# A pair's output transposed head by head in 64-row halves

## The chip, the cores and the metric

The kernel runs on one core of a Trainium2 chip. The metric is device time in microseconds, from start to end of one launch; less is better. Five engines work side by side: TensorE (matrix products and transposes, written to PSUM), VectorE, ScalarE, GpSimd, and SyncE, which here issues nearly all DMAs. They wait for one another on semaphores.

## What is computed

Attention over 4 batches of 8 heads, 576 tokens and 64 features a head, with rotary position; then a layer norm with a ReLU network of 2048 hidden features and a residual; then a gated block with a causal convolution of width 5. In short, all in float32:

```python
q, k = rotate(q), rotate(k)                       # [4, 8, 576, 64]
attn = exp(s - max(s)), s = q @ k.T / sqrt(64)
x = (attn / (sum(attn) + 1e-9)) @ v               # then [4, 576, 512]
x = x + relu(layernorm(x) * g_ln @ w_ch1) @ w_ch2
out = (sigmoid(causal_conv5(x, conv_w)) * (x @ w_val)) @ w_out
```

## The kernel before

Two parts follow each other on the core: attention, up to about 270 us, and the two dense blocks in five chunks of tokens behind it. The change touches attention alone.

**Pairs and rounds.** Two heads of one batch form a pair; there are 16. Each head has 64 features, so a pair fills the 128 partitions: head 0 in the rows 0 to 63, head 1 in 64 to 127. The 576 queries of a pair are cut in five tiles, four of 128 rows (`FULL`) and a tail of 64 (`TAIL`). The program is a loop of 17 rounds; round p does the first steps of pair p and the last ones of pair p - 1 (steps named "last ..."). Each engine goes through its own list, written out by hand: `PE_ORDER`, `ACT_ORDER` and `DVE_ORDER`. What an engine finds first in its list it does first, and it waits there if the semaphore isn't up.

**Steps of a tile.** "scores" (h, t): TensorE multiplies queries of tile t of head h with all keys, into the PSUM pair of banks `ps_scores[h]`; six products of 288 columns, three for each half of the keys, and the two halves of the rows side by side. VectorE takes the row maxima (L1173), ScalarE the exponentials with their sums (L1009, followed by a read of the accumulator, whose end gives the bank free). So scores (h, t + 1) waits for the exponentials of (h, t). "turn" t: TensorE transposes the probabilities in 64-row halves into three banks, `ps_turn[LOW]`, `[HIGH]` and `[TAILS]`; the low rows go to the first and the high rows to the second, side by side in the array (L790 to L806). ScalarE copies LOW out (L1016), VectorE HIGH (L1183) and TAILS (L1180).

**Values and tokens.** "values" (c, n): the product of transposed probabilities with v, for half c of the query columns, summed over n = 0 to 4 in `ps_out` (L825). ScalarE copies each half to `o_t` (L1022), which then holds the pair's output with features in the partitions and the 576 tokens in the columns. "last tokens" 0 transposes four blocks of 128 x 128 of it back into `ps_out` (L838), "last tokens" 1 the tail of 64 columns into columns 128 to 255 of `ps_turn[TAILS]` (L840). VectorE takes the reciprocals of the sums (L1191) and multiplies: one operation of 128 x 512 for the four tiles (L1196), one of 64 x 128 for the tail (L1200), both into a slot of `tokens_sb`. SyncE stores them to DRAM with two DMAs (L524, L527).

**What waits for the tokens.** "values" (0, 0) of the next pair writes `ps_out`, and waits until the first operation has read it. The turn of tile 3 writes the tail bank, and waits for the second one. "last tokens" 1 waits for the copy of TAILS of turn 2. On TensorE's list the two stand between turn 2, scores (0, 4) and scores (1, 4):

```python
("turn", ALL, 2), ("last tokens", 0, 0), ("scores", 0, 4), ("last tokens", 1, 0), ("scores", 1, 4),
("values", 0, 0), ("values", 0, 1),
```

**Rounds that differ.** In rounds 4 to 7 VectorE splits a piece of a weight (L1207) behind the maxima of scores (1, 4); in rounds 4 and 6 ScalarE prepares it. In rounds 14 and 15 VectorE and GpSimd also do the first statistics and scalings of the next stage. Round 16 has only last steps; TensorE goes on from it into the dense part (L898 to L900), whose first products follow the token transposes.

Of the kernel before, what the change touches and what calls it, by code (L numbers as in the profile page):

```python
# [9 lines left out]
ALU = mybir.AluOpType  # L10
# [3 lines left out]
P = 128  # L14
B, H, S, D = 4, 8, 576, 64
# [6 lines left out]
PAIRS = B * H // 2  # L22
NC = S // 2
QT = [(t * P, min(P, S - t * P)) for t in range((S + P - 1) // P)]
NQ = len(QT)
FULL = S // P
TAIL = S - FULL * P
UNITS = 2 * NQ
LOW, HIGH, TAILS = 0, 1, 2
ALL = 0  # L30
TOKENS_AFTER = 3
# [14 lines left out]
    ("scores", 0, 1), ("last values", 0, 3), ("last values", 0, 4), ("scores", 1, 1), ("turn", ALL, 0),  # L46
    ("scores", 0, 2), ("last values", 1, 0), ("last values", 1, 1), ("last values", 1, 2), ("scores", 1, 2),
    ("turn", ALL, 1), ("scores", 0, 3), ("last values", 1, 3), ("last values", 1, 4), ("scores", 1, 3),
    ("turn", ALL, 2), ("last tokens", 0, 0), ("scores", 0, 4), ("last tokens", 1, 0), ("scores", 1, 4),
    ("values", 0, 0), ("values", 0, 1),  # L50
]
ACT_ORDER = [
# [4 lines left out]
DVE_ORDER = [  # L57
    ("scores", 0, 0), ("last turn", HIGH, 3), ("scores", 1, 0), ("last turn", TAILS, 4), ("scores", 0, 1),
    ("scores", 1, 1), ("turn", HIGH, 0), ("scores", 0, 2), ("turn", TAILS, 0), ("scores", 1, 2), ("turn", HIGH, 1),
    ("turn", TAILS, 1), ("scores", 0, 3), ("scores", 1, 3), ("turn", HIGH, 2), ("turn", TAILS, 2),  # L60
    ("last tokens", 0, 0), ("scores", 0, 4), ("last tokens", 1, 0), ("scores", 1, 4), ("turn", TAILS, 3),
]

# [138 lines left out]
def program(nc, qk, v, cos, sin, ident, g_ln, w_ch1, w_ch2, w_val, conv_w, w_out, out):  # L202
# [3 lines left out]
    with ExitStack() as ctx:  # L206
# [28 lines left out]
        with ExitStack() as early:  # L235
            def tile(name, shape, dt=F32):
                return early.enter_context(nc.sbuf_tensor(name, shape, dt))
# [12 lines left out]
            v_tail = [[tile(f"v_tail{n}{h}", [P, D]) for h in range(2)] for n in range(2)]  # L250
            probs = [tile(f"probs{n}", [P, 2, S]) for n in range(2)]
            pt = tile("pt", [P, 2 * FULL + 1, S])
            o_t = tile("o_t", [P, S])
            tokens_sb = tile("tokens", [P, 2, NQ, P])
            ps_scores = [bank(f"ps_scores{h}", [P, 2, 512]) for h in range(2)]
            ps_turn = [bank(f"ps_turn{g}", [P, 512]) for g in range(3)]
# [3 lines left out]

        swapped_k = ps_scores[1][:, :, 0:NC]
        swapped_q = [ps_turn[0][:, 0:P], ps_turn[1][:, 0:S - P]]
        tail_tokens = ps_turn[TAILS][0:TAIL, P:2 * P]


        other = [spare[:, 2 * S + SLAB:3 * S + SLAB + NC],
# [211 lines left out]
        def _(sp):  # L478
# [41 lines left out]

            def store(pair):
                par = pair % 2
                sp.wait_ge(tokens_ready, 2 * pair + 1)
                sp.dma_start(x_dram[pair * S:pair * S + FULL * P, :].rearrange("(t p) n -> p t n", p=P),  # L524
                             tokens_of[par][:, 0:FULL, :]).then_inc(stored[par], 16)
                sp.wait_ge(tokens_ready, 2 * pair + 2)
                sp.dma_start(x_dram[pair * S + FULL * P:(pair + 1) * S, :],  # L527
                             tokens_of[par][0:TAIL, FULL, :]).then_inc(stored[par], 16)

# [205 lines left out]
        def _(pe):  # L735
# [91 lines left out]
                if n == FULL:  # L827
                    last_one.then_inc(out_ready, 1)

            def tokens(pair, n):  # L830


                pe.wait_ge(attn_copied, 2 * pair + 2)
                if n == 1:
                    pe.wait_ge(tails_ready, NQ * (pair + 1) + (TOKENS_AFTER if pair + 1 < PAIRS else 0))
                if n == 0:
                    for t in range(FULL):
                        last_one = pe.transpose(ps_out[:, t * P:(t + 1) * P], o_t[:, t * P:(t + 1) * P], id_sb[:, :])  # L838
                else:
                    last_one = pe.transpose(tail_tokens, o_t[:, FULL * P:S], id_sb[:, :])  # L840
                last_one.then_inc(tokens_turned, 1)

            def turn_rows(c, t):
                pe.wait_ge(normed, turned_at(c, t))
# [33 lines left out]
            for pair in range(PAIRS + 1):  # L878
                for kind, x, y in pe_steps(pair):
                    if kind == "scores":  # L880
                        scores(pair, x, y)
                    elif kind == "turn":
                        turn(pair, y)
                    elif kind == "last turn":
                        turn(pair - 1, y)
                    elif kind == "values":
                        values(pair, x, y)
                    elif kind == "last values":
                        values(pair - 1, x, y)
                    elif kind == "last tokens":  # L890
                        tokens(pair - 1, x)
                    elif kind == "next turn":
                        turn_rows(x, y)

# [250 lines left out]
        def _(dve):  # L1145
            for n in range(2):
                for h in range(2):
                    rows = slice((1 - h) * D, (2 - h) * D)
                    dve.memset(v_tail[n][h][rows, :], 0.0).then_inc(cleared_tails, 1)
            dve.memset(sums[:, :, :, :], 1.0).then_inc(cleared_sums, 1)  # L1150


# [33 lines left out]
            def tokens(pair, n):  # L1186
# [5 lines left out]
                    dve.wait_ge(inv_ready, pair + 1)  # L1192
                    at_least(dve, stored[par], 32 * (pair // 2))
                dve.wait_ge(tokens_turned, 2 * pair + n + 1)
                if n == 0:
                    dve.tensor_tensor(tokens_of[par][:, 0:FULL, :].rearrange("p t (h d) -> p t h d", h=2),  # L1196
                                      ps_out[:, :].rearrange("p (t h d) -> p t h d", h=2, d=D),
                                      inv[:, 0:FULL, :].unsqueeze(3).broadcast_to([P, FULL, 2, D]), ALU.mult).then_inc(tokens_ready, 1)
                else:
                    dve.tensor_tensor(tokens_of[par][0:TAIL, FULL, :].rearrange("p (h d) -> p h d", h=2),  # L1200
                                      tail_tokens.rearrange("p (h d) -> p h d", h=2),
                                      inv[0:TAIL, FULL, :].unsqueeze(2).broadcast_to([TAIL, 2, D]), ALU.mult).then_inc(tokens_ready, 1)

            def first_part(n, half):
                _, hi, lo, k = first_slabs[n]
# [177 lines left out]
```

## Time and profile before

| | |
|---|---|
| median of three runs | 799.05 us (798.75 to 799.05) |
| profiled execution | 797.57 us, its span 795.8 us |
| TensorE matmul busy | 772.4 us, 97% |
| TensorE weight load busy | 603.0 us, 76% |
| VectorE, ScalarE, GpSimd busy | 410.6, 310.1, 219.4 us |
| mean granted clock of TensorE | 0.991 |

The span is the time between the first and the last instruction that the hardware profiler recorded in one execution. Matrix products overlap in the array, so their busy times are a union, and "busy" is not "at its peak". In a timeline a row has a start, a duration, the engine, the line of the kernel, what is written and what is read, and in brackets how long the engine had been idle and who ended that.

### The profile page before, as it was taken

Reading aid. Unit: us, or ns where it says so; the run is one execution under the profiler, and the core shown is the slowest. Engines: PE = TensorE matmul, PEld = TensorE weight load, DVE = VectorE, ACT = ScalarE, POOL = GpSimd, SP = SyncE. Lnnn points to the kernel's source line nnn. Section 1 sums busy time; section 2 is a strip of 40 time slices with the busy share of each in tenths; the row PEclk is TensorE's granted clock in tenths of the full one; section 3 lists DMA queues with packets and bytes.
Section 4 is the critical chain, followed back from the end, with each engine's and each line's share of the span. In section 5 each row is a group of like instructions: output and inputs, shape, how many; then the busy total and the mean of one; then the engine's idle time right before and its main releaser. Section 6 shows DMA issues by size and latency. Waiting matters only on the chain.

```text
span 795.8 us, 13746 instructions
## 1 busy us (share of the span) xinstructions
PE 772.4 (97%) x5500; PEld 603.0 (76%) x5500; DVE 410.6 (52%) x751; ACT 310.1 (39%) x676; POOL 219.4 (28%) x130
## 2 busy tenths in 40 slices
PE   8999989999999999999999999999999999999996
PEld 4566666666666688888888888888888888889995
DVE  4777788777778643443623035622046440147216
ACT  3777776777777533233202123112132111132221
POOL 4999878898961000000001000000000010000002
PEclk8999999999999999999999999999999999999998
DMA  8687765577671643264002440020610030400800
GB/s 221 141 222 188 205 174 153 147 186 194 167 202 48 164 159 105 91 226 106 1 1 106 154 110 2 1 100 32 200 39 1 0 107 27 158 1 1 337 34 27
DMA packets 70735, 90.33 MB, mean 114 GB/s; under 512 B 24080, under 2 KB 52624, under 8 KB 67856
## 3 DMA queue, kind: packets, MB, share of 16 engines
q1 hardware_dynamic: 70240, 88.86, 39.0%
q8 instruction: 44, 0.72, 0.4%
q10 hardware_dynamic: 432, 0.59, 0.2%
q14 instruction: 19, 0.16, 0.1%
HBM read 62.53 MB, written 13.63 MB: 96 GB/s over the span
## 4 chain that ended last, share of the span: by engine, by line
PE 90%; DVE 6%; ACT 2%; issue 1%; DMA 1%; POOL 0%; SPq 0%; ACTq 0%; DVEq 0%; POOLq 0%
PE ps_out L825 10%; PE ps_y L899 8%; PE ps_y L898 8%; PE ps_y L900 8%; PE ps_h L899 8%; PE ps_h L898 8%; PE ps_h L900 8%; PE ps_scores L767 6%; PE ps_ring L898 4%; PE ps_ring L899 4%; PE ps_ring L900 4%; PE ps_turn L794 3%; DVE neg_max L1173 2%; PE ps_scores L769 2%; DVE w_lo L1207 1%
## 5 line engine op out<-in xcount | busy, mean ns | idle before, releaser
L1257 DVE SCALAR_TENSOR_TENSOR h_lo<-ps_h,h_hi 128x512 fp32r<-128x512 f32 (+1 forms) x80 | 51.0, 638 | 292.1 <-ACT h_hi L1064 292.1
L1064 ACT ACTIVATE h_hi<-ps_h 128x512 fp32r<-128x512 f32 (+1 forms) x80 | 44.5, 556 | 304.6 <-PE ps_h L900 304.5
L1009 ACT ACTIVATE probs<-ps_scores,neg_max 128x576 f32<-128x576 f32 (+1 forms) x160 | 118.6, 742 | 62.6 <-DVE neg_max L1173 61.1
L1173 DVE TENSOR_REDUCE neg_max<-ps_scores 128x1 f32<-128x576 f32 (+1 forms) x160 | 119.7, 751 | 44.8 <-PE ps_scores L769 36.2
L898 PE MATMUL ps_h<-normed_hi,w_hi 128*128 128x512 f32 (+1 forms) x320 | 119.7, 374 | 0.0
L899 PE MATMUL ps_h<-normed_lo,w_hi 128*128 128x512 f32 (+1 forms) x320 | 119.2, 373 | 0.0
L900 PE MATMUL ps_h<-normed_hi,w_lo 128*128 128x512 f32 (+1 forms) x320 | 119.2, 373 | 0.0
L898 PE MATMUL ps_y<-h_hi,w_hi 128*128 128x512 f32 (+1 forms) x320 | 118.9, 371 | 0.0
L900 PE MATMUL ps_y<-h_hi,w_lo 128*128 128x512 f32 (+1 forms) x320 | 118.3, 370 | 0.0
L899 PE MATMUL ps_y<-h_lo,w_hi 128*128 128x512 f32 (+1 forms) x320 | 118.3, 370 | 0.0
L689 POOL TENSOR_TENSOR rstd<-moments,eps 128x1 f32<-128x1 f32 x18 | 4.3, 240 | 401.4 <-DVE moments L1221 400.2
L767 PE MATMUL ps_scores<-moved 64*128 64x288 f32 (+1 forms) x420 | 90.0, 320 | 3.9 <-ACT probs L1009 3.9
L769 PE MATMUL ps_scores<-parts 64*128 64x288 f32 (+1 forms) x420 | 90.0, 320 | 0.0
L767 PEld LDWEIGHTS ps_scores<-moved 64*128 64x128 f32 (+1 forms) x420 | 57.1, 175 | 34.0 <-ACT probs L1009 17.3
L825 PE MATMUL ps_out<-pt,v_main 128*64 128x288 f32 x512 | 79.5, 421 | 1.1 <-ACT o_t L1022 0.6
L900 PEld LDWEIGHTS ps_h<-normed_hi,w_lo 128*128 128x128 f32 x320 | 60.2, 188 | 11.6
L899 PEld LDWEIGHTS ps_h<-normed_lo,w_hi 128*128 128x128 f32 x320 | 60.3, 188 | 11.3
L898 PEld LDWEIGHTS ps_h<-normed_hi,w_hi 128*128 128x128 f32 x320 | 60.3, 188 | 11.1
L898 PEld LDWEIGHTS ps_y<-h_hi,w_hi 128*128 128x128 f32 x320 | 60.4, 189 | 10.5
L899 PEld LDWEIGHTS ps_y<-h_lo,w_hi 128*128 128x128 f32 x320 | 60.4, 189 | 10.5
L900 PEld LDWEIGHTS ps_y<-h_hi,w_lo 128*128 128x128 f32 x320 | 60.4, 189 | 10.3
L769 PEld LDWEIGHTS ps_scores<-parts 64*128 64x128 f32 (+1 forms) x420 | 57.1, 175 | 0.0
(147 smaller groups left out, 1356.2 us busy)
## 6 DMA issues: line engine op xcount, KB each, us to landing
moved<-parts SPq DMA_DIRECT2D x28, 432.0 KB, 5.7
raw<-in_qk SPq DMA_DIRECT2D x15, 576.0 KB, 6.9
swapped<-in_qk SPq DMA_DIRECT2D x60, 144.0 KB, 5.3
spare<-in_w_ch SPq DMA_DIRECT2D x15, 512.0 KB, 3.8
v_main<-in_v SPq DMA_DIRECT2D x32, 128.0 KB, 2.4
x_scratch<-tokens SPq DMA_DIRECT2D x16, 256.0 KB, 2.4
wx_hi<-wo_hi_scratch SPq DMA_DIRECT2D x4, 1024.0 KB, 4.7
wx_lo<-wo_lo_scratch SPq DMA_DIRECT2D x4, 1024.0 KB, 8.4
```

The lines of the kernel that those rows point to most:

```text
L767: pe.matmul(ps_scores[h][0:rows, 0, 0:NC], moved[par][across, a, start:start + rows], moved[par][across, b, S:], start=opens, stop=closes)
L769: last_one = pe.matmul(ps_scores[h][0:rows, 1, 0:NC], parts[par][native, a, start:start + rows], parts[par][native, b, S + NC:], start=ope ...
L794: last_low = pe.transpose(ps_turn[LOW][:, (n - 1) * TAIL:n * TAIL], p[low, keys[n - 1]:keys[n - 1] + P], id_sb[low, low])
L825: last_one = pe.matmul(ps_out[h * D:(h + 1) * D, 0:NC], lhs, pt[:, block_, cols], start=(n == 0), stop=(n == FULL))
L898: pe.matmul(out_, w_hi, hi, start=opens, stop=False)
L899: pe.matmul(out_, w_hi, lo, start=False, stop=False)
L900: return pe.matmul(out_, w_lo, hi, start=False, stop=closes)
L1009: act.activation(p[0:rows, h, :].rearrange("p (c n) -> p c n", c=2), ps_scores[h][0:rows, :, 0:NC], ACT.Exp, bias=neg_max[0:rows, par, t, ...
L1064: act.activation(h_hi[:, f % 2, 0:CHS[c]], ps_h[f % 2][:, 0:CHS[c]], ACT.Relu).then_inc(h_hi_ready, 1)
L1173: dve.tensor_reduce(neg_max[0:rows, pair % 2, t, h:h + 1], ps_scores[h][0:rows, :, 0:NC], AX.XY, ALU.max, negate=True).then_inc(max_ready, 1)
L1207: dve.scalar_tensor_tensor(out=lo[:, half, :], in0=like(first_places[n], hi)[:, half, :], scalar=g_tile[:, k + half:k + half + 1], in1=hi[ ...
L1257: dve.scalar_tensor_tensor(out=h_lo[:, f % 2, 0:CHS[c]], in0=ps_h[f % 2][:, 0:CHS[c]], scalar=0.0, in1=h_hi[:, f % 2, 0:CHS[c]].bitcast(F3 ...
```

## The change

TensorE no longer transposes whole blocks. In one step behind scores (0, 4) it transposes `o_t` in ten pieces, for each of five tiles the 64 rows of head 0 and the 64 of head 1, each giving 128 x 64. Those of head 0 go to the columns 0 to 319 of `ps_out`, those of head 1 to the columns 128 to 447 of `ps_turn[TAILS]`. The last of each head raises `tokens_turned`. `o_t` has 640 columns now, the last 64 cleared once at the start, so that the fifth tile is a whole one. VectorE multiplies once for each head, 128 x 320, into the head's 64 columns of each tile's 128. It copies TAILS of turn 2 ahead of HIGH. The store waits for both heads, and then issues both DMAs.

```diff
--- before.py
+++ after.py
@@ -46,7 +46,7 @@
     ("scores", 0, 1), ("last values", 0, 3), ("last values", 0, 4), ("scores", 1, 1), ("turn", ALL, 0),
     ("scores", 0, 2), ("last values", 1, 0), ("last values", 1, 1), ("last values", 1, 2), ("scores", 1, 2),
     ("turn", ALL, 1), ("scores", 0, 3), ("last values", 1, 3), ("last values", 1, 4), ("scores", 1, 3),
-    ("turn", ALL, 2), ("last tokens", 0, 0), ("scores", 0, 4), ("last tokens", 1, 0), ("scores", 1, 4),
+    ("turn", ALL, 2), ("scores", 0, 4), ("last tokens", ALL, 0), ("scores", 1, 4),
     ("values", 0, 0), ("values", 0, 1),
 ]
 ACT_ORDER = [
@@ -57,7 +57,7 @@
 DVE_ORDER = [
     ("scores", 0, 0), ("last turn", HIGH, 3), ("scores", 1, 0), ("last turn", TAILS, 4), ("scores", 0, 1),
     ("scores", 1, 1), ("turn", HIGH, 0), ("scores", 0, 2), ("turn", TAILS, 0), ("scores", 1, 2), ("turn", HIGH, 1),
-    ("turn", TAILS, 1), ("scores", 0, 3), ("scores", 1, 3), ("turn", HIGH, 2), ("turn", TAILS, 2),
+    ("turn", TAILS, 1), ("scores", 0, 3), ("scores", 1, 3), ("turn", TAILS, 2), ("turn", HIGH, 2),
     ("last tokens", 0, 0), ("scores", 0, 4), ("last tokens", 1, 0), ("scores", 1, 4), ("turn", TAILS, 3),
 ]
 
@@ -250,7 +250,7 @@
             v_tail = [[tile(f"v_tail{n}{h}", [P, D]) for h in range(2)] for n in range(2)]
             probs = [tile(f"probs{n}", [P, 2, S]) for n in range(2)]
             pt = tile("pt", [P, 2 * FULL + 1, S])
-            o_t = tile("o_t", [P, S])
+            o_t = tile("o_t", [P, NQ * P])
             tokens_sb = tile("tokens", [P, 2, NQ, P])
             ps_scores = [bank(f"ps_scores{h}", [P, 2, 512]) for h in range(2)]
             ps_turn = [bank(f"ps_turn{g}", [P, 512]) for g in range(3)]
@@ -260,7 +260,7 @@
 
         swapped_k = ps_scores[1][:, :, 0:NC]
         swapped_q = [ps_turn[0][:, 0:P], ps_turn[1][:, 0:S - P]]
-        tail_tokens = ps_turn[TAILS][0:TAIL, P:2 * P]
+        turned_tokens = [ps_out[:, 0:NQ * D], ps_turn[TAILS][:, P:P + NQ * D]]
 
 
         other = [spare[:, 2 * S + SLAB:3 * S + SLAB + NC],
@@ -520,10 +520,9 @@
 
             def store(pair):
                 par = pair % 2
-                sp.wait_ge(tokens_ready, 2 * pair + 1)
+                sp.wait_ge(tokens_ready, 2 * pair + 2)
                 sp.dma_start(x_dram[pair * S:pair * S + FULL * P, :].rearrange("(t p) n -> p t n", p=P),
                              tokens_of[par][:, 0:FULL, :]).then_inc(stored[par], 16)
-                sp.wait_ge(tokens_ready, 2 * pair + 2)
                 sp.dma_start(x_dram[pair * S + FULL * P:(pair + 1) * S, :],
                              tokens_of[par][0:TAIL, FULL, :]).then_inc(stored[par], 16)
 
@@ -827,18 +826,19 @@
                 if n == FULL:
                     last_one.then_inc(out_ready, 1)
 
-            def tokens(pair, n):
+            def tokens(pair):
 
 
                 pe.wait_ge(attn_copied, 2 * pair + 2)
-                if n == 1:
-                    pe.wait_ge(tails_ready, NQ * (pair + 1) + (TOKENS_AFTER if pair + 1 < PAIRS else 0))
-                if n == 0:
-                    for t in range(FULL):
-                        last_one = pe.transpose(ps_out[:, t * P:(t + 1) * P], o_t[:, t * P:(t + 1) * P], id_sb[:, :])
-                else:
-                    last_one = pe.transpose(tail_tokens, o_t[:, FULL * P:S], id_sb[:, :])
-                last_one.then_inc(tokens_turned, 1)
+                if pair == 0:
+                    pe.wait_ge(cleared_tails, 5)
+                pe.wait_ge(tails_ready, NQ * (pair + 1) + (TOKENS_AFTER if pair + 1 < PAIRS else 0))
+                for t in range(NQ):
+                    for h in range(2):
+                        rows = slice(h * D, (h + 1) * D)
+                        last_one = pe.transpose(turned_tokens[h][:, t * D:(t + 1) * D], o_t[rows, t * P:(t + 1) * P], id_sb[rows, rows])
+                        if t == NQ - 1:
+                            last_one.then_inc(tokens_turned, 1)
 
             def turn_rows(c, t):
                 pe.wait_ge(normed, turned_at(c, t))
@@ -888,7 +888,7 @@
                     elif kind == "last values":
                         values(pair - 1, x, y)
                     elif kind == "last tokens":
-                        tokens(pair - 1, x)
+                        tokens(pair - 1)
                     elif kind == "next turn":
                         turn_rows(x, y)
 
@@ -1147,6 +1147,7 @@
                 for h in range(2):
                     rows = slice((1 - h) * D, (2 - h) * D)
                     dve.memset(v_tail[n][h][rows, :], 0.0).then_inc(cleared_tails, 1)
+            dve.memset(o_t[:, S:], 0.0).then_inc(cleared_tails, 1)
             dve.memset(sums[:, :, :, :], 1.0).then_inc(cleared_sums, 1)
 
 
@@ -1192,14 +1193,8 @@
                     dve.wait_ge(inv_ready, pair + 1)
                     at_least(dve, stored[par], 32 * (pair // 2))
                 dve.wait_ge(tokens_turned, 2 * pair + n + 1)
-                if n == 0:
-                    dve.tensor_tensor(tokens_of[par][:, 0:FULL, :].rearrange("p t (h d) -> p t h d", h=2),
-                                      ps_out[:, :].rearrange("p (t h d) -> p t h d", h=2, d=D),
-                                      inv[:, 0:FULL, :].unsqueeze(3).broadcast_to([P, FULL, 2, D]), ALU.mult).then_inc(tokens_ready, 1)
-                else:
-                    dve.tensor_tensor(tokens_of[par][0:TAIL, FULL, :].rearrange("p (h d) -> p h d", h=2),
-                                      tail_tokens.rearrange("p (h d) -> p h d", h=2),
-                                      inv[0:TAIL, FULL, :].unsqueeze(2).broadcast_to([TAIL, 2, D]), ALU.mult).then_inc(tokens_ready, 1)
+                dve.tensor_tensor(tokens_of[par][:, :, n * D:(n + 1) * D], turned_tokens[n].rearrange("p (t d) -> p t d", d=D),
+                                  inv[:, :, n:n + 1].broadcast_to([P, NQ, D]), ALU.mult).then_inc(tokens_ready, 1)
 
             def first_part(n, half):
                 _, hi, lo, k = first_slabs[n]
```

## Rows read from the trace of the kernel before

**Rows 1.** The page, section 1: busy us and share of each engine.

```profile
PE 772.4 (97%) x5500; PEld 603.0 (76%) x5500; DVE 410.6 (52%) x751; ACT 310.1 (39%) x676; POOL 219.4 (28%) x130
```

**Rows 2.** Busy by stretch, rounds 8-13: us, PE, PEld, DVE, ACT, POOL, clock, DMA.

```profile
148.00:231.00 83.00, 82.39 (x1029) 55.93 (x1028) 64.49 (x125) 63.09 (x155) 71.35 (x28) 1.00 0.71 180
```

**Rows 3.** Timeline of ScalarE, round 13: start, duration, engine, line, operation.

```profile
225.46 0.20 ACT L1009 ACTIVATION_READ_ACCUMULATOR probs<-ps_scores,neg_max 128x1 f32 x1
...
226.55 0.19 ACT L1009 ACTIVATION_READ_ACCUMULATOR probs<-ps_scores,neg_max 128x1 f32 x1
226.64 0.58 ACT L1016 COPY pt<-ps_turn 128x512 f32<-128x512 f32 x1
```

**Rows 4.** Timeline of VectorE in round 13.

```profile
225.79 0.68 DVE L1183 COPY pt<-ps_turn 128x512 f32<-128x512 f32 x1
226.39 0.28 DVE L1180 COPY pt<-ps_turn 128x128 f32<-128x128 f32 x1
226.59 0.21 DVE L1191 RECIPROCAL inv<-safe_sums 128x10 f32<-128x10 f32 x1
226.83 0.69 DVE L1196 TENSOR_TENSOR tokens<-ps_out,inv 128x512 f32<-128x512 f32 x1
...
228.10 0.27 DVE L1200 TENSOR_TENSOR tokens<-ps_turn,inv 64x128 f32<-64x128 f32 x1
228.30 0.74 DVE L1173 TENSOR_REDUCE neg_max<-ps_scores 64x1 f32<-64x576 f32 x1
229.62 0.29 DVE L1180 COPY pt<-ps_turn 128x128 f32<-128x128 f32 x1 [0.59 <-PE ps_turn L806]
```

**Rows 5.** Timeline of TensorE in round 13.

```profile
224.91 0.21 PE L790 MATMUL ps_turn<-ident,probs 64*128 64x64 f32 x1
...
225.41 0.22 PE L806 MATMUL ps_turn<-ident,probs 64*128 64x64 f32 x1
225.56 0.66 PE L838 MATMUL ps_out<-ident,o_t 128*128 128x128 f32 x4
226.15 0.34 PE L767 MATMUL ps_scores<-moved 64*64 64x288 f32 x1
...
227.02 0.34 PE L767 MATMUL ps_scores<-moved 64*64 64x288 f32 x1
...
227.20 0.29 PE L767 MATMUL ps_scores<-moved 64*64 64x288 f32 x1
...
227.34 0.29 PE L767 MATMUL ps_scores<-moved 64*64 64x288 f32 x1
...
227.66 0.46 PE L825 MATMUL ps_out<-pt,v_main 128*64 128x288 f32 x2
...
228.79 0.27 PE L790 MATMUL ps_turn<-ident,probs 64*128 64x64 f32 x1
```

**Rows 6.** Groups by shape, out of PSUM: count, busy us, mean ns, idle us.

```profile
L1334 DVE TENSOR_TENSOR spare<-ps_ring,spare 128x256 f32<-128x256 f32 x2 | 0.8, 418 | 0.0
```

**Rows 7.** Timelines of VectorE, ScalarE and TensorE in round 4, and behind it.

```profile
87.47 2.51 DVE L1207 SCALAR_TENSOR_TENSOR w_lo<-spare,g_ln,w_hi 128x512 fp32r<-128x512 f32 x1
...
91.52 0.19 ACT L1009 ACTIVATION_READ_ACCUMULATOR probs<-ps_scores,neg_max 128x1 f32 x1
...
91.77 0.40 PE L767 MATMUL ps_scores<-moved 64*128 64x288 f32 x1 [0.69 <-ACT probs L1009]
```

**Rows 8.** Timelines of ScalarE and VectorE in round 14.

```profile
241.19 0.19 ACT L1009 ACTIVATION_READ_ACCUMULATOR probs<-ps_scores,neg_max 128x1 f32 x1
...
242.14 0.69 DVE L1196 TENSOR_TENSOR tokens<-ps_out,inv 128x512 f32<-128x512 f32 x1
```

**Rows 9.** Timeline of TensorE behind round 15: turn 4 of the last pair.

```profile
262.03 0.24 PE L790 MATMUL ps_turn<-ident,probs 64*128 64x64 f32 x1 [0.28 <-ACT pt L1016]
```

**Rows 10.** Timeline of TensorE in round 16, at the end of attention.

```profile
269.51 0.66 PE L838 MATMUL ps_out<-ident,o_t 128*128 128x128 f32 x4 [0.49 <-ACT o_t L1022]
...
270.03 0.48 PE L898 MATMUL ps_h<-normed_hi,w_hi 128*128 128x512 f32 x1
```

## The prediction

> **What bounds the kernel now.** I read the shares of the page first: TensorE is busy for 772.4 of 795.8 us [rows 1]. The reader sees an engine with some 23 us of idle time in all, so a gain must come from less TensorE time, from shorter spacing, or from a gate that opens sooner. Then a table by stretch: in rounds 8 to 13 TensorE is busy for 82.39 of 83.00 us at the full granted clock while VectorE, ScalarE and GpSimd have 10 to 20 us to spare [rows 2]. The change touches the attention rounds alone, once in each. So I followed the last part of one quiet round, 13, through the timelines of three engines: what ScalarE delivers [rows 3], what VectorE does without a pause between 225.79 and 229.04 [rows 4], and when TensorE starts each step [rows 5].
>
> The reading that decides is one interval. The first value product of the new pair starts at 227.66, though the scores ahead of it, which end at 227.34 + 0.29 = 227.63, would let it start some 0.1 earlier: a step that waits for nothing starts 0.07 before such an end, as scores (0,4) does at 226.15 behind the transposes that end at 226.22 [rows 5]. It waits for the first token operation, which reads ps_out: that runs 226.83 to 227.52 [rows 4], and the product starts 0.14 later. In rounds 1 to 15 this distance is the same 0.14. TensorE looks full, yet here its start is set by VectorE.
>
> **Part 1: what TensorE can save in place.** The four full transposes and the tail transpose go, ten 64-row transposes come. Before: turn 2 starts at 224.91, the four at 225.56, scores (0,4) at 226.15, then the tail, scores (1,4) at 227.02, values at 227.66: 2.75 us from turn to values [rows 5]. The ten have the form of the turn's: its nine slots, two halves side by side, start from 224.91 to 225.41, 0.062 apart, each 0.22 long [rows 5]. Five slots are thus 0.25 + 0.22 = 0.47 us. Scores of the tail hand over to row halves after 0.32 to their last product and one more spacing of 0.14, some 0.45, and to values after 0.61 - 0.07 = 0.54. By spacing alone the steps would need about 0.55 (turn) + 0.45 + 0.3 (transposes) + 0.54 = 1.84 us, 0.9 less. But scores (0,4) needs bank ps_scores[0], given free by the exponentials that end at 225.66, and scores (1,4) those that end at 226.74 [rows 3]; TensorE follows such an end by 0.06, as at 91.77 behind 91.71 [rows 7] (225.66 is far before the old 226.15, so this gate did not show). New: scores (0,4) at 225.72, first transpose near 226.18, last one begun near 226.43 and ended at 226.65, scores (1,4) at 226.80, 0.22 earlier than before and able to hand over to values at 227.34.
>
> A rule bears against this part. A 64x128 weight load of the turn lies beside its partner of the other half, which the 0.062 spacing shows [rows 5]. The Trainium skill, page "TensorE: Matmul & The Clock Gate", section "LDWEIGHTS (loading the stationary operand)", says that a load costs by its columns and not by its rows, so ten half loads would cost twice five whole ones. By that rule with no overlap, the second rival below would be the forecast; by the row, the halves cost nothing extra.
>
> **Part 2: the DVE order and the token operations.** TAILS and HIGH of turn 2 change places; their spacings are 0.60 and 0.20 in either order [rows 4], the reciprocal still ends at 226.80 and the tail copy, which the transposes wait for, ends near 226.07 and not at 226.67. The high copy ends 0.2 later, 226.67, well before values need it. The first token operation can start as before at 226.83, since the transposes are signalled near 226.68: slack 0.12 to the reciprocal.
> The new operation, 128x320, has no row. Bounds: 128x256 took 418 ns in the same kind of operation out of PSUM [rows 6], 128x512 took 0.69 [rows 4]. The line through 0.27 (64x128) and 0.69 gives 0.27 + 192 x 1.09 ns = 0.48; from 418 ns with the same slope it is 0.49. I take 0.48.
> The Trainium skill, page "VectorE: DVE Perf Modes", section on the TRN2 errata, gives 120 cycles plus one per element from PSUM at 0.96 GHz, an estimate of 0.46 for 320 elements and 0.66 for 512, where the trace has 0.69; by it the sum below would be 0.2 to 0.4 us lower.
> So the first operation ends at 227.31, 0.21 sooner, and values start at 227.31 + 0.14 = 227.45. The other gates are open by then: scores at 227.34, the low copy ended at 227.22 [rows 3]. Gain 0.21. The second operation costs 0.48 and not 0.27, 0.21 more, so the chain operation, maximum, operation, maximum has the old length: the last maximum starts at 226.83 + 1.47 = 228.30 either way [rows 4].
> The second operation also frees the tail bank for turn 3, queued on TensorE behind the values: it ends near 228.38, opening at 228.52; TensorE arrives at 227.45 + 1.13 = 228.58 [rows 5]. Slack 0.06, no cost. The exponentials of both tails run when they did, which is 0.21 later against TensorE; VectorE waits 0.59 for turn 3 before its next copy [rows 4], which swallows it. If that cover went, 0.21 would be lost again.
>
> **Part 3: which rounds keep it.** Nine rounds like 13 (1 to 3, 8 to 13): 9 x 0.21 = 1.89 us.
> Rounds 4 to 7 carry a weight split on VectorE, 2.51 us behind the last maximum [rows 7]. There TensorE idles at the next turn and again 0.69 before scores (0,1), released by VectorE and then ScalarE; VectorE's chain has its old length, so the early values only lengthen the idle time: 0.
> Rounds 14 and 15: the exponentials come late, and scores (0,4) waits for them already: at 241.38 + 0.06 = 241.44 in round 14 [rows 8], and likewise in 15. The transposes move behind it: signalled at 241.44 + 0.45 + 0.25 + 0.22 + 0.04 = 242.40, so the first operation starts 0.26 later than 242.14 [rows 8]; values by +0.26 - 0.21 = +0.05. Round 14: +0.05, the rest hides in VectorE's wait. In round 15 the same +0.26 is passed on by the last maximum, exponentials and low copy to turn 4, which TensorE reaches 0.28 us before it may start, released by that copy [rows 9]: +0.26.
> Round 16: the transposes start at 269.51 and the first product of the next stage at 270.03 [rows 10]. Five slots take some 0.15 less (between 0.11 and 0.24): -0.15.
> The stores: the first DMA waits for the second operation, at most 1 us later. Behind it on SyncE's queue are the tail's store and the v loads for values a round away, and in round 15 the residual reads; the slots of tokens_sb are needed two rounds later. The clearing of 64 columns of o_t at the start lies ahead of the first load's arrival. Both at 0.
>
> **Sum**: -1.89 + 0.05 + 0.26 - 0.15 = -1.73 us. The profiled execution took 797.57 us (795.8 of it the span): 795.8 for its like. The median of the runs is 799.05, 1.48 above; I carry the difference over: 797.3.
>
> **The rivals.** Let x be the further delay of the first token operation beyond my figures, and d the time of a 128x320 operation. The sum moves by 15x and by 20(d - 0.482) (nine rounds once, four twice, round 14 once, round 15 twice), as long as the slacks hold.
> 1. *The halves do not lie side by side.* Then head 0's last transpose is the ninth of ten: 226.18 + 8 x 0.062 + 0.22 + 0.03 = 226.93, x = 0.10 in thirteen rounds, 0.25 in rounds 14 and 15, and 0.3 more in round 16: -1.73 + 1.3 + 0.5 + 0.3 = +0.4, so 799.4. For it: output to another bank and other operands than in the turn. Against it: the same shape ran side by side throughout [rows 5].
> 2. *The strided token operation is dear (the other side).* Two operations of full 128x512 cost, 0.69: 20 x 0.21 = 4.2, and the second one ends at 228.80, so turn 3 opens at 228.94 against 228.79 before, 9 x 0.15 = 1.35 more: -1.73 + 4.2 + 1.35 = +3.8, so 802.9. It decides from d = 0.57, where the sum is nil. For it: runs of 64 elements at a stride of 128, and a broadcast factor for each. Against it: the old operation had a broadcast factor too and took 0.69, on a line with the plain 418 ns.
> 3. *More comes through.* If the operation takes 0.42, the sum is -1.73 - 1.24 = -3.0, 796.1. It could go on to -8 only if TensorE's 0.9 came through in nine rounds, which the ends at 226.74 [rows 3] forbid.
> 4. *It does not do what it says*: the new waits on attn_copied and the tails stall TensorE after scores (0,4). Both are past by then; a stall of 0.1 in each would give x = 0.1, about 798.8.
>
> **How the numbers follow.** Forecast 0.52 (its own range 796.7 to 798.0), the first and fourth rival together 0.27, the second 0.10, the third 0.11. A measurement of this kernel can tell about 0.2%, 1.6 us, from no change, and the forecast of 1.73 lies almost on it: of its 0.52, 0.34 count as faster. With the third rival faster is 0.45; no change is 0.18 + 0.25 = 0.43; slower 0.12. The range 795.6 to 799.9 leaves out most of the second rival and the far end of the third, under 0.2.
>
> **What would show it.** Right: the first token operation lasts 0.48 and starts 0.03 after the reciprocal in the quiet rounds; values 0.14 behind its end, and 0.21 sooner after scores (1,3); a quiet round some 14.76 long and not 14.97; the rounds with a split unchanged in length; turn 4 of round 15 after 0.5 us of idle time; ten 64-row transposes in pairs, 0.062 apart. Wrong: values starting 0.14 behind nothing of VectorE (another gate took over), turn 3 waiting for the second operation, a token operation over 0.57, or transposes at single spacing.

## The result

The changed kernel takes 794.37 us, the median of 15 runs (792.95 to 797.22), against 799.05 us before (15 runs beside it, 797.26 to 804.06). The ratio is 0.9936, with a 95% interval of 0.9917 to 0.9956: 0.64% faster, some 5 us. The prediction was 797.3 us, 1.7 us faster, in a range of 795.6 to 799.9. The sign is right; the gain is three times the forecast, and the time lies below the range.

The profiled execution took 796.42 us, its span is 794.6, so it shows only 1.2 us of the 5. The page of the changed kernel, section 1:

```profile
PE 767.3 (97%) x5580; PEld 601.0 (76%) x5580; DVE 409.7 (52%) x752; ACT 310.1 (39%) x676; POOL 217.8 (27%) x130
```

TensorE has 80 more instructions and 5.1 us less busy time than in [rows 1], and VectorE as much work as before. The timeline of VectorE in a quiet round (12), from the last copy of turn 2 on; columns as in [rows 3]:

```profile
210.30 0.28 DVE L1181 COPY pt<-ps_turn 128x128 f32<-128x128 f32 x1
210.50 0.68 DVE L1184 COPY pt<-ps_turn 128x512 f32<-128x512 f32 x1
211.09 0.21 DVE L1192 RECIPROCAL inv<-safe_sums 128x10 f32<-128x10 f32 x1
211.35 0.49 DVE L1196 TENSOR_TENSOR tokens<-ps_out,inv 128x320 f32<-128x320 f32 x1
211.76 0.74 DVE L1174 TENSOR_REDUCE neg_max<-ps_scores 64x1 f32<-64x576 f32 x1
212.42 0.47 DVE L1196 TENSOR_TENSOR tokens<-ps_turn,inv 128x320 f32<-128x320 f32 x1
```

The first token operation takes 0.49 us where it took 0.69 [rows 4], and starts 0.05 behind the reciprocal. TensorE in the same round:

```profile
208.92 0.39 PE L766 MATMUL ps_scores<-moved 64*128 64x288 f32 x1
...
209.42 0.21 PE L789 MATMUL ps_turn<-ident,probs 64*128 64x64 f32 x1
...
210.22 0.35 PE L766 MATMUL ps_scores<-moved 64*64 64x288 f32 x1
...
210.72 0.24 PE L839 MATMUL ps_out<-ident,o_t 64*128 64x64 f32 x1
210.73 0.27 PE L839 MATMUL ps_turn<-ident,o_t 64*128 64x64 f32 x1
210.81 0.22 PE L839 MATMUL ps_out<-ident,o_t 64*128 64x64 f32 x1
...
211.03 0.22 PE L839 MATMUL ps_turn<-ident,o_t 64*128 64x64 f32 x1
211.30 0.34 PE L766 MATMUL ps_scores<-moved 64*64 64x288 f32 x1
...
211.99 1.19 PE L824 MATMUL ps_out<-pt,v_main 128*64 128x288 f32 x8
213.15 0.24 PE L789 MATMUL ps_turn<-ident,probs 64*128 64x64 f32 x1
```

Ten transposes in pairs, the pairs 0.06 apart, from 210.72 to 211.25. Values start 211.99 - 208.92 = 3.07 us behind scores (1,3), before 3.25 (227.66 in [rows 5] less 224.41, by the row below), and 0.15 behind the end of the first token operation, as before. Turn 3 follows values after 1.16, before after 1.13 [rows 5]. Scores (1,3) of round 13 before:

```profile
224.41 0.39 PE L767 MATMUL ps_scores<-moved 64*128 64x288 f32 x1
```

**Where the time went.** I took the first maximum of each round as a mark, and the distance to the next round's as its length (us):

| | before | after | difference | forecast |
|---|---|---|---|---|
| start to round 0 | 12.06 | 15.12 | +3.06 | 0 |
| rounds 0, 1 | 30.93 | 31.14 | +0.21 | -0.21 |
| rounds 2, 3 | 29.96 | 29.64 | -0.32 | -0.42 |
| rounds 4 to 7 (weight splits) | 67.28 | 64.37 | -2.91 | 0 |
| rounds 8 to 12 | 74.84 | 74.12 | -0.72 | -1.05 |
| round 13 | 14.98 | 15.12 | +0.14 | -0.21 |
| round 14 | 15.31 | 15.49 | +0.18 | +0.05 |
| from round 15's mark to the end | 550.40 | 549.60 | -0.80 | +0.11 |

Two lines stand out: the rounds with a weight split, and the start. Both turned out to be largely the same thing, VectorE and GpSimd in each other's way: some 0.5 of the 0.73 us a round of the one (the rest goes with the copy's earlier start), and 2.4 of the 3.06 us of the other.

**The split.** GpSimd and then VectorE in round 4 of the changed kernel:

```profile
89.03 2.63 POOL L675 TENSOR_TENSOR parts<-raw,zeros 128x1152 fp32r<-128x1152 f32 x1 [1.86 <-PE ps_scores L768]
91.74 2.96 POOL L678 TENSOR_TENSOR parts<-raw,parts 128x1152 fp32r<-128x1152 f32 x1
...
90.46 1.75 DVE L1202 SCALAR_TENSOR_TENSOR w_lo<-spare,g_ln,w_hi 128x512 fp32r<-128x512 f32 x1
92.13 0.28 DVE L1181 COPY pt<-ps_turn 128x128 f32<-128x128 f32 x1
```

and GpSimd in round 4 of the kernel before, to be laid beside the split in [rows 7]:

```profile
86.29 3.15 POOL L676 TENSOR_TENSOR parts<-raw,zeros 128x1152 fp32r<-128x1152 f32 x1 [2.31 <-PE ps_scores L769]
89.52 2.96 POOL L679 TENSOR_TENSOR parts<-raw,parts 128x1152 fp32r<-128x1152 f32 x1
```

The split took 2.51 us [rows 7] and takes 1.75. In both kernels it ends 0.55 behind GpSimd's copy into `parts`. That copy starts 0.15 behind the end of scores (1,4), which the change brings forward (from the round's first maximum to the copy 13.34 us before, 13.13 after); the split starts behind VectorE's chain, which it leaves where it was (14.52 and 14.56). So the split's start moved from 1.18 to 1.43 us behind the copy's, and the copy itself went from 3.15 to 2.63.

**The start.** VectorE's last rotation of pair 0 is one row of the groups by shape of the changed kernel:

```profile
L1168 DVE TENSOR_TENSOR tokens<-raw,swapped 128x448 f32<-128x448 f32 x1 | 3.0, 3032 | 0.0
```

It took 3.03 us from 12.16 on. GpSimd's first rotation of pair 1 had started at 12.11:

```profile
12.11 2.61 POOL L665 TENSOR_TENSOR raw<-raw,cos 128x1152 f32<-128x1152 f32 x1 [10.24 <-DMA swapped<-in_qk]
```

In the profiled execution of the kernel before the same operation took 0.62 us, from 11.34 on, and GpSimd started at 12.16, when it was over:

```profile
11.34 0.62 DVE L1167 TENSOR_TENSOR tokens<-raw,swapped 128x448 f32<-128x448 f32 x1
12.16 2.61 POOL L666 TENSOR_TENSOR raw<-raw,cos 128x1152 f32<-128x1152 f32 x1 [10.30 <-DMA swapped<-in_qk]
```

So 2.41 us of the later start are the operation's own length; it also began 0.82 later. Which of the two engines comes first differs between executions; GpSimd's start waits for a DMA in either kernel. That the 15 times of the changed kernel fall in two groups, nine from 792.95 to 794.57 and six from 796.42 to 797.22, with the profiled one in the upper, fits with it. The kernel before has such a group too, four of 15 from 803.30 to 804.06 above eleven up to 800.93; no profile shows one of these four.

### The profile page after: what moved, and what is told of

Same layout as the page of the kernel before. It is cut to its first block, busy times and chain, and to the rows that moved or that the text cites. A ratio compares the mean times of both kernels' runs of the same rounds, so it can differ in the third digit from the quotient of the medians.

```text
span 794.6 us, 13907 instructions
## 1 busy us (share of the span) xinstructions
PE 767.3 (97%) x5580; PEld 601.0 (76%) x5580; DVE 409.7 (52%) x752; ACT 310.1 (39%) x676; POOL 217.8 (27%) x130
## 4 chain that ended last, share of the span: by engine, by line
PE 83%; DVE 7%; DMA 3%; ACT 2%; POOL 2%; issue 2%; SPq 1%; ACTq 0%; DVEq 0%; POOLq 0%
PE ps_y L899 9%; PE ps_y L900 9%; PE ps_y L898 9%; PE ps_h L898 8%; PE ps_h L899 8%; PE ps_h L900 8%; PE ps_out L824 8%; PE ps_scores L766 5%; PE ps_ring L899 4%; PE ps_ring L898 4%; PE ps_ring L900 4%; DVE neg_max L1174 2%; PE ps_turn L793 2%; DMA moved<-parts 2%; PE ps_scores L768 1%
```

## The experiments

Theory P: the gain in the rounds 4 to 7 comes from the distance between the starts of GpSimd's copy and VectorE's split. Rivals: it is an accident of that execution's late start (rival S); or it is a direct effect of the other transposes and operations. To keep the start out of all comparisons, the experiments have one wait more. Times are medians, ratios against the kernel before, run beside them. Kernels 1 to 4, 5 to 8 and 9 form three groups, beside which the kernel before took 799.50, 800.37 and 799.99 us; across groups the ratios are the safer comparison. e1, e3, e5, e6 and e9 are built on the kernel before, e2, e4, e7 and e8 on the changed one.

### 1 and 2. Both kernels with the start held apart

```diff
             def prepare(pair):
                 par, before = pair % 2, prepared_by(pair - 1)
+                if pair == 1:
+                    pool.wait_ge(first_prepared, 9)
```

GpSimd's first rotation of pair 1 waits until VectorE has done all of its own.

> The kernel before, with one wait more: GpSimd's first rotation (pair 1) starts only when VectorE's first rotation is done. In the profile of after, that last VectorE operation ran beside GpSimd's first and took 3.03 us, against 0.62 us in the profile of before where it ended 0.2 us ahead. Theory P (phase between VectorE and GpSimd): the wait fixes the start at the short case, rounds 4 to 7 stay at 17.2, 16.5, 17.1, 16.5 us with a split of 2.51 us, quiet rounds at 14.97; the time is that of the kernel before's short runs, about 798, ratio 0.997 to 1.000. Rival S (the split's length is an accident of the late start of that one execution): the same here, 2.51 us, as the start is early.

> The changed kernel with the same wait. Theory P: the start is always early (first maximum near 12.2 us and not 15.1), and rounds 4 to 7 still take 16.4 and 15.8 us with a split of 1.76 us; about 793, and 4.4 us under e1 (9 quiet rounds x 0.155 + 4 x 0.72, less 0.5 at the end). Rival S: with the early start the split is 2.51 us again, rounds 4 to 7 as long as before, 1 to 1.5 us under e1.

Measured: e1 799.14 us (797.38 to 801.15, 12 runs), ratio 0.9992 (0.9971 to 1.0013); e2 793.3 us (792.57 to 794.64, 6 runs), 0.9914 (0.9887 to 0.9941). The upper group of the changed kernel's times doesn't occur, nor that of the kernel before in e1. By the medians e2 is 5.8 us below e1, 1.4 more than forecast; in the profiles it is 5.0, and 1.5 of that is the clock in one round of e1 (below). Splits: 2.50 to 2.51 us in e1, 1.75 to 1.77 in e2; rounds 4 to 7: 17.16, 16.50, 17.12, 16.47 against 16.41, 15.77, 16.41, 15.78. Rival S falls: with an early start the split is short in the changed kernel and long in the other.

The profile of e1 holds one more difference: its round 8 took 16.50 us, and not 14.95 as in the profile of the kernel before. Busy time by stretch in e1 (columns: us, PE, PEld, DVE, ACT, POOL busy, granted clock, DMA share, GB/s):

```profile
135.00:142.00 7.00, 5.73 (x65) 3.56 (x64) 6.96 (x12) 3.98 (x11) 5.29 (x2) 1.00 0.46 117
142.00:150.00 8.00, 7.89 (x86) 5.27 (x86) 4.26 (x9) 4.80 (x13) 7.92 (x4) 0.79 0.72 185
```

The mean granted clock is 0.79 in the second stretch, 3.4 us of it at 1.2 GHz in place of 2.4, behind a stretch in which TensorE idled for 1.27 of 7 us behind the split. That cost 1.5 us. The execution of the kernel before has the same idle time and no drop, so it does not always follow; of the eleven profiles, only this one shows such a drop in these rounds.

### 3 and 4. Split and copy never side by side

```diff
                 at_least(pool, scores_ready, UNITS * (pair - 1) if pair >= NATIVE + 2 else 0)
+                if 6 <= pair <= 9:
+                    pool.wait_ge(slab_lo, pair - 5)
```

GpSimd prepares the pairs 6 to 9 in the rounds 4 to 7, and `slab_lo` counts the splits.

> e1, with GpSimd's copy into parts waiting for the weight split in rounds 4 to 7, so the two never run side by side. Theory P: the split takes 0.75 us as those of the same form later in the kernel, the idle time of TensorE behind it (0.59 and 0.69) goes, rounds 4 to 7 shorten by 1.2 to 1.8 us each, some 6 us in all: 792 to 793. GpSimd gives up 1.9 us a round out of 2.3 us idle. A rival: GpSimd's later end delays the moves of q and k until they gate the next scores; then rounds 5 to 8 are longer again and the gain is under 3 us.

> e2 with the same separation. Theory P: nothing is left of the extra gain in rounds 4 to 7; e4 is below e3 by 13 x 0.155 less 0.5, 1.5 us, and not by 4.4. About 791. If the four rounds owe their gain to something other than the collision of split and GpSimd, e4 is below e3 by 4 us again.

Measured: e3 791.15 us (790.98 to 792.32, 6 runs), 0.9888 (0.9862 to 0.9915); e4 789.8 us (788.84 to 791.55, 6 runs), 0.987 (0.9843 to 0.9897). VectorE and then GpSimd in round 4 of e3:

```profile
88.01 0.73 DVE L1211 SCALAR_TENSOR_TENSOR w_lo<-spare,g_ln,w_hi 128x512 fp32r<-128x512 f32 x1
...
88.92 2.64 POOL L680 TENSOR_TENSOR parts<-raw,zeros 128x1152 fp32r<-128x1152 f32 x1 [4.41 <-DVE w_lo L1211]
91.64 2.65 POOL L683 TENSOR_TENSOR parts<-raw,parts 128x1152 fp32r<-128x1152 f32 x1
```

The split takes 0.73 us alone. GpSimd's next operation, which took 2.96 in both kernels above, takes 2.65: the collision costs it time too. This one wait on GpSimd makes e3 8.0 us faster than e1. Its rounds 4 to 7 take 15.61, 14.99, 15.61, 14.99: between the two profiles 6.05 us are gained there, as forecast, and 1.5 in round 8 by the clock drop of e1. Whether the 2 us beyond the forecast in the medians are such drops in other executions is not shown. GpSimd's later end costs nothing. And e4 is 1.35 us below e3 (1.1 in the profiles), not 5.8 as e2 below e1: without the collision all that is left of the change is its gain in quiet rounds. Its rounds 4 to 7: 15.46, 14.85, 15.47, 14.83, 0.15 less each, as the others.

### 5 and 9. More work for VectorE

Here the transposes and orders are the old ones, and only the split's start is pushed back, by one or two reciprocals of 128x10 that no other work reads (the declarations of `nudge` and `nudged` are left out here):

```diff
+                at = HALVES * n + half
+                for m in range(2):                                   # e9: range(1), and the wait is for 1 + at
+                    dve.wait_ge(nudged, 1 if at == 0 else 1 + 2 * at - 1 + m)
+                    dve.reciprocal(nudge[:, 1 - at % 2, m, :], nudge[:, at % 2, m, :]).then_inc(nudged, 1)
                 dve.wait_ge(slab_hi, HALVES * n + half + 1)
```

> e1 with more work for VectorE: two reciprocals of 128x10 into a tile that nothing reads, ahead of the weight split in rounds 4 to 7, about 0.25 us. In e1 the split starts 1.18 us behind GpSimd's copy into parts, that copy takes 3.14 us and the split 2.51; in e2 it starts 1.43 behind, and they take 2.63 and 1.76. Theory P (only the distance between the two starts matters): with 0.25 more, e5 has the split at 1.43 behind, copies of 2.63, splits of 1.76, and rounds 4 to 7 shorter by 0.5 us each although VectorE does more: 2 us under e1. Rival (the gain of e2 in these rounds is TensorE's earlier scores or other transposes, and not the distance): copies and splits as in e1, or shifted, and the rounds 0 to 0.25 us longer than in e1.

> e5 with one reciprocal in place of two, so the split starts about 1.28 us behind GpSimd's copy (1.18 in e1, 1.38 in e5). If the copy of 3.14 us belongs to a split that starts before some point between them, and all else follows from its end, there are two outcomes: a copy of 2.63 and a split of 3.18 - 1.28 = 1.90, the rounds 0.5 us shorter than in e1 and as long as in e5; or a copy of 3.14 and a split of 2.41, the rounds as long as in e1. Theory P allows no value between.

Measured: e5 796.61 us (795.88 to 796.83, 9 runs), 0.9944 (0.9925 to 0.9963); e9 796.8 us (796.18 to 797.49, 10 runs), 0.9955 (0.9935 to 0.9976); e1 had 799.14 and 0.9992. VectorE and then GpSimd in round 4 of e5:

```profile
87.45 0.27 DVE L1214 RECIPROCAL nudge<-nudge 128x10 f32<-128x10 f32 x2
87.65 1.80 DVE L1216 SCALAR_TENSOR_TENSOR w_lo<-spare,g_ln,w_hi 128x512 fp32r<-128x512 f32 x1
...
86.27 2.64 POOL L680 TENSOR_TENSOR parts<-raw,zeros 128x1152 fp32r<-128x1152 f32 x1 [2.31 <-PE ps_scores L773]
```

The kernel does more and takes 2.5 us less than e1 by the medians, 3.8 by the ratios; rounds 4 to 7 of the profiles give 2.0 of it. The profiles also differ by the 1.5 of e1's round 8, in favour of e5, and from round 15's mark on by 1.2 the other way (1.4 in e9), in the dense blocks; why these take longer there is open. Rounds 4 to 7 are 16.62, 15.99, 16.63, 16.00, each 0.5 below e1, by the 0.51 that the copy no longer loses. With one reciprocal the splits start 1.30 behind the copy and take 1.88 to 1.89, and the rounds are those of e5. Over all kernels:

| split starts behind the copy | copy | split | in |
|---|---|---|---|
| 1.18 us | 3.14 | 2.51 | before, e1 |
| 1.30 | 2.64 | 1.88 | e9 |
| 1.38 | 2.64 | 1.81 | e5 |
| 1.43 | 2.63 | 1.76 | after, e2 |
| 1.47 | 2.63 | 1.70 | order alone (6) |
| 1.70 | 2.63 | 1.49 | HIGH first (7) |
| not side by side | 2.64 | 0.73 | e3, e4 |

Every split ends 0.55 behind its copy. From 1.30 on the copy keeps its length; at 1.18 it loses 0.51 and the split with it. The Trainium skill, page "SBUF — State Buffer", section "Who interferes with whom", says that a VectorE instruction with two SBUF inputs contends with a GpSimd instruction that reads SBUF, through a shared read interface, and that one of the two is blocked until the other is done. The split has two such inputs, the copy reads SBUF, and the rows agree as far as the split, 0.73 alone, ends 0.55 behind the copy's end wherever it starts. They do not agree in that the copy, first to start, loses 0.51 at 1.18; here the measurement decides, and what makes the difference between 1.18 and 1.30 is open.

### 6. The order of the change alone

```diff
-    ("turn", ALL, 2), ("last tokens", 0, 0), ("scores", 0, 4), ("last tokens", 1, 0), ("scores", 1, 4),
+    ("turn", ALL, 2), ("scores", 0, 4), ("last tokens", 0, 0), ("last tokens", 1, 0), ("scores", 1, 4),
...
-    ... ("turn", HIGH, 2), ("turn", TAILS, 2),
+    ... ("turn", TAILS, 2), ("turn", HIGH, 2),
```

> e1 with the order of the change alone: both token steps of TensorE behind scores (0,4), TAILS of turn 2 copied ahead of HIGH, but whole 128x128 transposes and the operations of 128x512 and 64x128. If the gain in quiet rounds is the first token operation's shorter time (0.49 against 0.69), this has none: transposes from about 226.26 on round 13's scale, signalled near 226.9, operation of 0.69, values 0.1 us later than before; quiet rounds 14.97 to 15.10 and not 14.82. If the order alone brings it, quiet rounds of 14.8. Rounds 4 to 7 depend on where the split falls against GpSimd's copy: scores (1,4) is not earlier, so 2.51 us splits, or 1.76 if the first operation is late by 0.1 us or more.

Measured: 798.23 us (797.87 to 799.07, 12 runs), 0.9978 (0.9962 to 0.9995). Quiet rounds take 15.20 us, 0.22 more than in e1, above my 15.10. VectorE in a quiet round (12), and the value product behind it:

```profile
211.38 0.21 DVE L1193 RECIPROCAL inv<-safe_sums 128x10 f32<-128x10 f32 x1
211.83 0.69 DVE L1198 TENSOR_TENSOR tokens<-ps_out,inv 128x512 f32<-128x512 f32 x1 [0.24 <-PE ps_turn L842]
...
212.66 1.19 PE L827 MATMUL ps_out<-pt,v_main 128*64 128x288 f32 x8 [0.33 <-DVE tokens L1198]
```

VectorE waits 0.24 us for the whole transposes behind scores (0,4), the operation has its 0.69, and values start 0.14 behind it. So the order alone loses in quiet rounds, and it is the faster transposes that keep the operation on time, and its size that brings the gain. By the medians e6 is still 0.9 us below e1, which the intervals don't tell from nothing: the later chain puts the split 1.47 behind the copy, and rounds 4 to 7, 16.55, 15.92, 16.57 and 15.95, give back 2.3 us.

### 7. The VectorE copies in the old order

```diff
-    ... ("turn", TAILS, 2), ("turn", HIGH, 2),
+    ... ("turn", HIGH, 2), ("turn", TAILS, 2),
```

> e2 with the swap of the two VectorE copies undone: HIGH of turn 2 ahead of TAILS. The transposes wait for TAILS, which ends 0.60 us later: they start near 226.82 on the scale of round 13, and scores (1,4), the first token operation and values follow by 0.4 to 0.5 us. Quiet rounds of 15.2 to 15.3, longer than in the kernel before (14.97): about 5 us over e2. If the swap is of no account, as e2.

Measured: 800.87 us (799.58 to 802.10, 12 runs), 1.0002 (0.9986 to 1.0019). Quiet rounds take 15.43 us, 0.6 more than in e2 and above the forecast of 15.2 to 15.3. TensorE's transposes in round 12, VectorE behind them, and values:

```profile
214.31 0.24 PE L841 MATMUL ps_out<-ident,o_t 64*128 64x64 f32 x1 [0.48 <-DVE pt L1183]
...
214.94 0.49 DVE L1198 TENSOR_TENSOR tokens<-ps_out,inv 128x320 f32<-128x320 f32 x1 [0.65 <-PE ps_turn L841]
...
215.58 1.19 PE L826 MATMUL ps_out<-pt,v_main 128*64 128x288 f32 x8 [0.35 <-DVE tokens L1198]
```

The token operation waits 0.65 us for the transposes, and TensorE 0.48 for the copy of TAILS. The swap of two entries is a condition of the whole change: without it the kernel is 7.6 us above e2 by the medians, 7.0 by the ratios, and as slow as before.

### 8. The transposes of rounds 14 and 15 in TensorE's idle time

```diff
     steps = steps_of(PE_ORDER, pair)
+    if pair in (PAIRS - 2, PAIRS - 1):
+        steps = [s for s in steps if s[0] != "last tokens"]
+        steps = after(steps, ("turn", ALL, 2), ("last tokens", ALL, 0))
```

> e4 with the token transposes of rounds 14 and 15 ahead of scores (0,4), in the 0.52 us for which TensorE waits there for the exponentials in e2 and e4 anyway. TAILS of turn 2 is copied by then. The first token operation starts 0.35 us earlier in each, values 0.3 us earlier: 0.6 us under e4, about 789.2; the quiet rounds as in e4. If TensorE's start of round 15's turn 4 hangs on other work, half of that.

Measured: 789.23 us (788.55 to 789.86, 4 runs), 0.9859 (0.9833 to 0.9885). In e4's profile round 14 takes 15.50 us, here 15.15; from round 15's mark to the first dense product it is 24.94 there and 24.60 here. The forecast was 0.3 for each of the two rounds. VectorE in round 14:

```profile
234.21 0.20 DVE L1199 RECIPROCAL inv<-safe_sums 128x10 f32<-128x10 f32 x1
234.47 0.49 DVE L1203 TENSOR_TENSOR tokens<-ps_out,inv 128x320 f32<-128x320 f32 x1
```

The operation follows the reciprocal at once, where it idled for 0.38 us in the changed kernel. This kernel beats both: 1.4% below the kernel before. Of the step from e4, 0.57 us by the medians, the intervals don't tell whether it is real; the two profiles agree with the forecast, one execution each.

## Why the prediction was right and wrong

**The step that failed: part 3, "rounds 4 to 7: 0".** It was a term of the sum put at nothing, and it measured -2.91 us, more than the whole forecast of -1.73. The argument had two halves. That VectorE's chain up to the last maximum keeps its length was right. That the split behind it keeps its 2.51 us was not looked at: I took the duration from a row as if it were a property of the instruction. The trace of before showed the same form at 0.75 us twelve times later in the kernel, one row of its groups by shape:

```profile
L1305 DVE SCALAR_TENSOR_TENSOR w_lo<-spare,g_ln,w_hi 128x512 fp32r<-128x512 f32 x12 | 8.5, 749 | 3.6 <-ACT w_hi L1108 3.6
```

GpSimd's copy beside the split was stretched to 3.15 us from its usual 2.64. Both were signs that the duration is a collision's. The change moved the two parties against each other by 0.25 us: the copy with scores (1,4), forward, and the split with VectorE, not at all. Kernels 5 and 9 show that this distance alone is worth 0.5 us a round; the other 0.2 goes with the copy's start 0.2 earlier against VectorE, whose end the split follows (argued from the rows). The prediction counted the earlier scores (1,4) for TensorE only, and not for GpSimd, which waits for the same semaphore. That the distance moved the favourable way was luck: nothing in the prediction weighed it. What its sum of -1.73 stands for, the change without the collision, is e4 against e3: -1.35.

**Part 2, the quiet rounds: mechanism right, size a little under.** Values do follow the first token operation by 0.14 to 0.15, the operation took 0.49 (492 ns in the mean, the second one 473; forecast 0.48), and values come 0.18 earlier against the scores before them (forecast 0.21). Kernels 6 and 7 confirm from two sides that this operation's end sets the round. A round gained only 0.15: turn 3 starts 0.03 later behind values. The slack of 0.06 against the second operation did not run out there, since that operation ends at 212.89, 0.26 before turn 3; what costs the 0.03 is open. Seven of the nine rounds (2, 3, 8 to 12) gave 1.04 us where 1.47 was forecast; in the profiled execution round 1 took 0.60 longer, with a wait of 0.5 for the DMA of moved q and k, and round 13 0.14 longer, but in e2 against e1 they gave 0.12 and 0.07. (Round 0, 0.39 shorter, can't be counted as a gain of the change: TensorE's mean granted clock in it was 0.78 before and 0.89 after.) In round 13 TensorE starts the scores of round 14 late by 0.07 us behind turn 3 where it normally overlaps, for moved q and k, the slower of whose two DMAs landed 8.3 us after its issue; e8 has 14.83 us there. It comes and goes between executions.

**Part 1: right in its gates.** Scores (1,4) start 0.05 behind the exponentials' end, at 211.30, and the transposes ran in pairs 0.06 apart, with loads of 64 rows. The rule of the Trainium skill, page "TensorE: Matmul & The Clock Gate", section "LDWEIGHTS (loading the stationary operand)", under which ten half loads would cost twice five whole ones, set no time here: the pairs followed each other after 0.06 us, so the halves cost nothing extra. (Where the prediction says that by this rule the second rival would be the forecast, the first is meant, 799.4.) TensorE's 5.1 us less busy time was worth nothing by itself: between 148 and 231 us it was busy for 82.39 of 83.00 us before [rows 2] and for 81.61 after.

**Part 3, rounds 14 to 16: direction right, too small.** Round 14 lost 0.18 where 0.05 was forecast. In the changed kernel:

```profile
240.91 0.34 PE L766 MATMUL ps_scores<-moved 64*64 64x288 f32 x1 [0.52 <-ACT probs L1009]
...
242.59 0.46 PE L824 MATMUL ps_out<-pt,v_main 128*64 128x288 f32 x2 [0.35 <-DVE tokens L1196]
```

Scores (0,4) wait as foreseen, but VectorE started its operation 0.14 behind the end of the transposes, not the 0.04 that I had taken. Round 15's turn 4 starts behind 0.43 us of idle time, forecast 0.5, and the first product of the next stage 0.45 behind the transposes' start, 0.07 less than in [rows 10] where 0.15 was forecast. From round 15's mark to the first product of the dense part it takes 24.94 us and took 24.67 before; in e2 and e1 24.93 and 24.65, in e4 and e3 24.94 and 24.66: 0.27 or 0.28 more each time, where +0.11 was forecast. To the end of the kernel the changed one is nevertheless 0.8 us shorter in its profile, but e2 is only 0.1 shorter than e1: the rest arises in the last chunk, behind 705 us, where TensorE of the kernel before waits 0.36 us for a DMA and the changed one does not. It differs between executions.

**The rivals.** None of them was this. The slower one (a dear token operation) fell with 0.49 us, the halves did lie side by side, and "more comes through" had the right sign by the wrong way, a shorter operation. The unknown that the range should have held was another engine's phase.

## What to carry to other kernels

A duration read from a trace may hold a wait: compare it with the same form elsewhere, and if it is longer, find who runs beside it, before taking it as fixed in a sum. When a change moves one event, list every engine that waits for it, the ones off the critical path too, and ask what they will then lie beside. And where two engines collide, keep them apart with a wait on the one that has slack: one such wait was worth more here (8 us, e3 against e1) than the change (5 us).

## What the runs showed of the hardware

- A VectorE operation with two SBUF inputs, 128x512 in float32, takes 0.73 us alone and up to 2.51 beside a GpSimd operation on SBUF that takes 2.64 alone; it ends 0.55 behind that one's end, wherever it starts in it between 1.18 and 1.70 us. GpSimd's next operation then takes 2.96 and not 2.65, in all 32 cases.
- GpSimd's copy is lengthened from 2.64 to 3.14 when the other starts 1.18 us in, and not at 1.30 or later; at the kernel's start, 0.05 us in, it was not lengthened either (2.61). What sets the point is open.
- Adding 0.27 us of VectorE work in each of four rounds made these rounds 2.0 us shorter, and the kernel 2.5 us faster by the medians.
- A product of VectorE out of PSUM, 128x320, took 473 and 492 ns in the mean, near the line through 418 for 256 and 692 for 512 columns, which gives 487.
